# A fused attention and two-MLP kernel: the second chunk's loads, the weight splits and the first gate put in another order

## The chip, the cores and the metric

The kernel runs on one core of a Trainium2 chip. A core has five engines, each with an instruction queue of its own: TensorE (PE in the profile), VectorE (DVE), ScalarE (ACT), GpSimd (POOL) and SyncE (SP), which here only issues DMA transfers. They are ordered among each other by semaphores alone. The metric is the time of one execution on the device in microseconds; the kernel before takes 594.31 us (median of three, 594.15 to 594.68).

## The reference

Three stages in float32. First a recurrent attention over 768 positions, for 2 batches and 8 heads of 48 features:

```python
for t in range(S):
    cur = einsum('bhd,bhe->bhde', u[None] * kt, vt)
    y[:, :, t] = einsum('bhd,bhde->bhe', rt, state + cur)
    state = wt[:, :, :, None] * state + einsum('bhd,bhe->bhde', kt, vt)
```

`u` gives the present token another weight than the state has; that is the bonus product `u * k`. Then two MLPs on the 1536 resulting rows of 384 features, with 1536 hidden features each:

```python
xn = x / sqrt(mean(x * x) + 1e-6) * rms_g
x1 = (silu(xn @ w_gate) * (xn @ w_val)) @ w_out
x2 = ((x1 @ w_a) * (x1 @ w_b)) @ w_out2
```

## The kernel before, in words

**The work.** The sequence is cut into 6 chunks of 128 positions; a chunk of both batches is 256 columns. Attention inside a chunk goes by levels: 7 levels with L = 1, 2, 4, ... 64, each a product of keys and queries on TensorE into `a_ps` (`level`, L928 to L955), after which VectorE scales the queries (`update_r`, L741) and puts the products into place (`put_own`, `put_level`), and GpSimd scales the keys (`update_k`, L499) by products of decays that form a tree (`double_products`, L343; level 0 also has `own`, L915, with the bonus product `ku`). The last two levels and the diagonal blocks are copied by ScalarE (`put_wide` L556, `diag` L587). Then come the product with the values (`attend`), the state, the mean square, a Newton step for the inverse root (L825 to L827), the normalised rows and their split into two parts.

**Two parts per matrix.** TensorE works with a high and a low part of each operand and makes three products of them (`three`, L1063 to L1065). Activations and weights must be split: ScalarE writes the high part (`split_hi`, L540), VectorE or GpSimd the low part, raw minus high (`low_part`, L368). The 18 weight steps of the first MLP (768 columns each) are loaded into 6 slots, `raw_load(s)`: from step 6 on a load waits until the low part of step s-6 is written. Before, low parts 4, 5 and 12 to 17 are GpSimd's (`POOL_LO`), the others VectorE's.

**Order.** Chunk 0 runs alone (slots k = 0 to 35 of `attention(0, k)`). Then there are 9 items of 12 steps j: items 0 to 5 are the first MLP on chunk n, items 6 to 8 the second MLP. A step is a gate product g(j) into `g_ps`, a value product v(j) into `v_ps` and the down product d(j-1) into `o_ps`; between these three, item n has the slots 3j, 3j+1 and 3j+2 of the attention of chunk n+1. The dictionary `STEADY` (and `FIRST` for chunk 0) says in which slot a part of it stands; level li stands in slot 2·li. Every engine walks through the same steps in program order, so that what stands ahead in a queue and waits holds all that is behind it. g(j) waits for ScalarE's gated copy of g(j-1) (`gated_done`, L679), v(j) for VectorE's product `hid` (L883), d(j) for VectorE's low part of h (L893), which follows ScalarE's high part (L695).

**Chunk 1 in the queue of loads.** SyncE issues the loads in one order: raw weights 0 to 3, `v_first`, the scale column, v, raw weights 4 to 11, and only then w, r, k and v of chunk 1. The bonus product of chunk 1, `bonus_k(1)` (L627), stands on ScalarE in slot 33 of chunk 0 and waits for k; level 0 of chunk 1 (L915, slot 0 of item 0, between g(0) and v(0)) waits for it. `keep_warm` (L1106) issues products whose result nobody reads.

Of the kernel before, what the change touches and what calls it, by code (L numbers as in the profile page):

```python
# [45 lines left out]
NQ = S // C  # L46
# [20 lines left out]
FIRST = dict(diag=(9, 13), r_flat=(None, None), k_token=17, kt_copy=(19, 19), attend=16, evict=(17, 18),  # L67
             sums=(None, None), s_update=29, mean=18, inverse=20, newton=22, norm=24, split=25)
BONUS_AHEAD = 33

WARM_FIRST, WARM_LEVEL, WARM_TAIL, WARM_BETWEEN = 18, 3, 2, 10
# [34 lines left out]
EARLY_HI = {0: (0, 1, 2), 2: (3, 4), 4: (5,), 28: (6, 7), 29: (8,), 30: (9,)}  # L106
FIRST_HI = {0: (10,), 1: (11,), 2: (12,), 3: (13,), 4: (14,), 5: (15,), 6: (16,), 7: (17,)}

EARLY_LO = {11: (0, 1), 13: (2,), 14: (3,)}
POOL_LO = (4, 5, 12, 13, 14, 15, 16, 17)  # L110
POOL_EARLY = 2
FIRST_LO = {0: (6,), 1: (7,), 2: (8,), 3: (9,), 4: (10,), 5: (11,)}
# [24 lines left out]
def constant_columns():  # L137
# [7 lines left out]
    return np.concatenate(cols, 1).astype(np.float32)  # L145

# [8 lines left out]
def build(nc, r_t, k_t, w_t, v_s, v_first, u_col, g_col, shape_consts, wts1, wts2, out):  # L155
    ctx = ExitStack()
    with ctx:
# [212 lines left out]
        def wait_split(queue, n):  # L370

            if n in POOL_LO:
                queue.wait_ge(wlo_pool, POOL_LO.index(n) + 1)
            else:
                queue.wait_ge(wlo_done, n + 1 - len([z for z in POOL_LO if z < n]))


        @block.sync
        def _(sp):
# [58 lines left out]
            for q in range(NQ):  # L438
# [31 lines left out]
        def _(pool):  # L470
# [40 lines left out]
            for n in POOL_LO[:POOL_EARLY]:  # L511
                low_part(nc.gpsimd, pool, n).then_inc(wlo_pool, 1)
            for q in range(1, NQ):
                if q <= 2:
                    pool.wait_ge(wlo_pool, (POOL_EARLY, len(POOL_LO))[q - 1])
# [5 lines left out]
                if q == 1:  # L521
                    pool.wait_ge(k_upd, update_n(q, NL - 1, B - 1))
                    for n in POOL_LO[POOL_EARLY:]:
                        low_part(nc.gpsimd, pool, n).then_inc(wlo_pool, 1)
# [679 lines left out]
```

## Time and profile before

| | |
|---|---|
| median of three executions | 594.31 us |
| the profiled execution | 593.57 us |
| its span, first to last instruction | 591.6 us |
| mean granted TensorE clock | 0.980 |
| TensorE matmuls busy | 561.1 us (95%) |
| VectorE, ScalarE, GpSimd busy | 285.8, 245.1, 120.3 us |

The span is 1.97 us shorter than the execution that it was taken from. Times within the trace count from the start of the span. Busy time of TensorE includes products that wait for nothing but run at a low clock; a clock of 1.00 is 2.4 GHz, 0.50 is 1.2 GHz. An L number is a line of the kernel before.

### The profile page before, as it was taken

To read this page: it belongs to the slowest core of one execution; us is meant where nothing else is said; L and a number is where in the kernel's file an instruction comes from. 1 tells how busy PE (TensorE), PEld (TensorE's weight loads), DVE (VectorE), ACT (ScalarE), POOL (GpSimd) and SP (SyncE) were. 2 spreads that over 40 slices of the span, in tenths; PEclk is the share of its full clock that TensorE was granted. 3 is DMA by queue.
4 is the path that set the end of the run, shared out by engine and by line. 5 is a ranking of instruction groups with operands and counts; after the bars stand their busy time and mean duration, and the time that the engine had idled before them with its cause. 6 is when DMAs were issued, how large, how long until landed. Compare 5 with 4: busy or idle time off the path is not lost.

```text
span 591.6 us, 13948 instructions
## 1 busy us (share of the span) xinstructions
PE 561.1 (95%) x5984; PEld 493.5 (83%) x5984; DVE 285.8 (48%) x525; ACT 245.1 (41%) x533; POOL 120.3 (20%) x140
## 2 busy tenths in 40 slices
PE   7785998999999999999999999999999999999997
PEld 7575887989888988889889998888888888888885
DVE  6554947582777459456835477412232121322211
ACT  2563575346536551853465466322123222322222
POOL 6834654253037005502500000000000000000000
PEclk9796998999999999999999999999999999999999
DMA  7462242002110201110001900000001000010001
GB/s 202 171 186 60 82 128 76 31 5 60 34 33 3 67 28 34 42 53 3 3 1 30 425 35 2 0 1 0 1 1 54 0 1 0 1 54 0 1 0 53
DMA packets 10764, 29.03 MB, mean 49 GB/s; under 512 B 1776, under 2 KB 4688, under 8 KB 9936
## 3 DMA queue, kind: packets, MB, share of 16 engines
q1 hardware_dynamic: 10304, 27.57, 14.6%
q8 instruction: 47, 0.77, 0.5%
q10 hardware_dynamic: 400, 0.58, 0.4%
q14 instruction: 13, 0.11, 0.1%
HBM read 25.29 MB, written 2.36 MB: 47 GB/s over the span
## 4 chain that ended last, share of the span: by engine, by line
PE 70%; DVE 10%; ACT 6%; issue 5%; DMA 1%; POOL 0%; SPq 0%; ACTq 0%; DVEq 0%
PE g_ps L1063 7%; PE v_ps L1063 7%; PE g_ps L1064 7%; PE g_ps L1065 7%; PE v_ps L1065 7%; PE v_ps L1064 7%; PE o_ps L1069 5%; PE o_ps L1063 4%; PE o_ps L1064 4%; PE o_ps L1065 4%; PE o_ps L1070 3%; DVE arena L741 2%; DVE arena L805 2%; PE a_ps L945 2%; DVE diag L761 1%
## 5 line engine op out<-in xcount | busy, mean ns | idle before, releaser
L883 DVE TENSOR_TENSOR hid<-v_ps,hid 128x256 f32<-128x256 f32 (+1 forms) x108 | 55.4, 513 | 203.2 <-PE v_ps L1065 177.8
L695 ACT ACTIVATE h_both<-hid 128x256 fp32r<-128x256 f32 (+1 forms) x108 | 52.7, 488 | 168.7 <-DVE hid L883 168.3
L1063 PE MATMUL g_ps<-x_hi,w_hi 128*128 128x256 f32 (+1 forms) x324 | 105.3, 325 | 7.9 <-ACT hid L679 5.8
L1063 PE MATMUL v_ps<-x_hi,w_hi 128*128 128x256 f32 (+1 forms) x324 | 106.3, 328 | 0.0
L1064 PE MATMUL v_ps<-x_lo,w_hi 128*128 128x256 f32 (+1 forms) x324 | 103.8, 320 | 0.0
L1065 PE MATMUL v_ps<-x_hi,w_lo 128*128 128x256 f32 (+1 forms) x324 | 103.8, 320 | 0.0
L499 POOL TENSOR_TENSOR arena<-arena 112x256 f32<-112x256 f32 x82 | 82.3, 1017 | 105.1 <-PE a_ps L945 89.4
L1064 PE MATMUL g_ps<-x_lo,w_hi 128*128 128x256 f32 (+1 forms) x324 | 103.1, 318 | 0.0
L1065 PE MATMUL g_ps<-x_hi,w_lo 128*128 128x256 f32 (+1 forms) x324 | 103.1, 318 | 0.0
L679 ACT ACTIVATE hid<-g_ps 128x256 f32<-128x256 f32 (+1 forms) x108 | 49.0, 454 | 126.4 <-PE g_ps L1065 125.7
L893 DVE TENSOR_TENSOR h_both<-hid,h_both 128x256 fp32r<-128x256 f32 (+1 forms) x108 | 60.0, 556 | 50.1 <-ACT h_both L695 49.8
L1069 PE MATMUL o_ps<-h_both,w_hi 128*128 128x512 f32 x216 | 82.4, 411 | 0.3 <-DVE h_both L893 0.3
L741 DVE TENSOR_TENSOR arena<-arena 112x512 f32<-112x512 f32 x82 | 71.9, 884 | 9.7 <-PE a_ps L953 4.9
L1063 PEld LDWEIGHTS g_ps<-x_hi,w_hi 128*128 128x128 f32 x324 | 61.2, 189 | 18.3 <-issue 6.3
L1063 PEld LDWEIGHTS v_ps<-x_hi,w_hi 128*128 128x128 f32 x324 | 62.3, 192 | 5.9 <-issue 1.0
L1065 PEld LDWEIGHTS v_ps<-x_hi,w_lo 128*128 128x128 f32 x324 | 62.3, 192 | 4.2
L1064 PEld LDWEIGHTS v_ps<-x_lo,w_hi 128*128 128x128 f32 x324 | 62.4, 192 | 4.2
L1065 PEld LDWEIGHTS g_ps<-x_hi,w_lo 128*128 128x128 f32 x324 | 61.5, 190 | 4.2
L1064 PEld LDWEIGHTS g_ps<-x_lo,w_hi 128*128 128x128 f32 x324 | 61.3, 189 | 4.1
L1070 PE MATMUL o_ps<-h_both,w_lo 128*128 128x256 f32 x216 | 60.7, 281 | 0.0
L1069 PEld LDWEIGHTS o_ps<-h_both,w_hi 128*128 128x128 f32 x216 | 41.0, 190 | 8.4 <-issue 0.9
L1063 PE MATMUL o_ps<-h_both,w_hi 128*128 128x512 f32 x108 | 42.1, 390 | 0.2 <-DVE h_both L893 0.2
(97 smaller groups left out, 705.0 us busy)
## 6 DMA issues: line engine op xcount, KB each, us to landing
x<-wts SPq DMA_DIRECT2D x18, 384.0 KB, 3.6
arena<-wts SPq DMA_DIRECT2D x6, 1152.0 KB, 12.3
arena<-w_t SPq DMA_DIRECT2D x6, 448.0 KB, 4.5
arena<-r_t SPq DMA_DIRECT2D x12, 192.0 KB, 3.8
arena<-v_s SPq DMA_DIRECT2D x6, 384.0 KB, 3.2
arena<-k_t SPq DMA_DIRECT2D x5, 448.0 KB, 4.8
out<-x SPq DMA_DIRECT2D x4, 384.0 KB, 2.9
arena<-v_first SPq DMA_DIRECT2D x2, 384.0 KB, 6.6
```

The costliest lines, as they stand in the source:

```text
L499: nc.gpsimd.tensor_tensor(e, e, tot, ALU.mult).then_inc(k_upd, 1)
L679: nc.scalar.activation(hid[:, i % 2, 0:width(n)], g_ps[:, 0:width(n)], ACT.Copy if ITEMS[n][0] else ACT.Silu).then_inc(gated_done, 1)
L695: nc.scalar.activation(h_part(i, h_hi), hid[:, i % 2, 0:width(n)], ACT.Copy)\
L741: nc.vector.tensor_tensor(o, o, tot, ALU.mult).then_inc(r_upd, 1)
L805: nc.vector.reduce_sum(square_sum[0:ROWS, c * C:(c + 1) * C], squares.rearrange("p g t -> p t g"), axis=AX_X)\
L883: nc.vector.tensor_tensor(both, v_ps[:, 0:width(n)], both, ALU.mult).then_inc(hid_done, 1)
L893: nc.vector.tensor_tensor(h_part(i, h_lo), both, h_part(i, h_hi).bitcast(F32), ALU.subtract)\
L1063: nc.tensor.matmul(o, w_hi[w][:, f], hi, start=start, stop=False)
L1064: nc.tensor.matmul(o, w_hi[w][:, f], lo, start=False, stop=False)
L1065: return nc.tensor.matmul(o, w_lo[w][:, f], hi, start=False, stop=stop)
L1069: nc.tensor.matmul(o.rearrange("p (o t) -> p o t", o=2), w_hi[w][:, f], both, start=start, stop=False)
L1070: return nc.tensor.matmul(o[:, 0:N], w_lo[w][:, f], both[:, 0], start=False, stop=stop)
```

## The change

Seven edits, all in the first 112 us of the program:

- SyncE's order: `v_first` stands after raw load 1, then raw load 2 and the rest up to 5; w and r of chunk 1 come next, then raw loads 6 to 8, k, raw load 9, v, and raw loads 10 to 17. The two halves of `v_first` get a semaphore each.
- All 18 low parts are VectorE's. Ahead of item 0 stand 0 to 6 (0 to 4 in slot 13, 5 in slot 17, 6 in slot 19), then one in each of the steps 0 to 10 of item 0.
- High parts: 0 to 8 stand ahead of item 0, in slots 0, 2, 8, 14, 18 and 28 (before: 0 to 9, in 0, 2, 4 and 28 to 30), then one per step.
- Chunk 0: the diagonal copy of the second batch stands in slot 11, not 13.
- The attention of chunk 1 stands one slot later in item 0 (`place_of`), so that v(0) follows g(0) directly.
- `bonus_k(1)` stands on ScalarE right behind the first gated copy.
- `keep_warm`: 16 not 18 at the start, 8 not 10 ahead of item 0, none after the last level and after `attend` of chunk 0.

```diff
-FIRST = dict(diag=(9, 13), ...
+FIRST = dict(diag=(9, 11), ...
+LATER = 1
-WARM_FIRST, WARM_LEVEL, WARM_TAIL, WARM_BETWEEN = 18, 3, 2, 10
+WARM_FIRST, WARM_LEVEL, WARM_TAIL, WARM_BETWEEN = 16, 3, 0, 8
...
-EARLY_HI = {0: (0, 1, 2), 2: (3, 4), 4: (5,), 28: (6, 7), 29: (8,), 30: (9,)}
-EARLY_LO = {11: (0, 1), 13: (2,), 14: (3,)}
-POOL_LO = (4, 5, 12, 13, 14, 15, 16, 17)
+EARLY_HI = {0: (0, 1), 2: (2,), 8: (3,), 14: (4,), 18: (5, 6), 28: (7, 8)}
+EARLY_LO = {13: (0, 1, 2, 3, 4), 17: (5,), 19: (6,)}
+FIRST_HI = {j: (j + 9,) for j in range(NSTEPS - 9)}
+FIRST_LO = {j: (j + 7,) for j in range(NSTEPS - 7)}
...
+def place_of(n, k):
+
+    return k if n else k - LATER
...
-            for s in range(RAW_SLOTS - 2, 2 * RAW_SLOTS):
+            for s in range(3, RAW_SLOTS):
                 raw_load(s)
+            load_wr(1)
+            for s in range(RAW_SLOTS, RAW_SLOTS + 3):
+                raw_load(s)
+            load_k(1)
+            raw_load(RAW_SLOTS + 3)
+            load_v(1)
+            for s in range(RAW_SLOTS + 4, NSTEPS):
+                raw_load(s)
...
-                if k == BONUS_AHEAD and q < NQ - 1:
+                if k == BONUS_AHEAD and 0 < q < NQ - 1:
                     bonus_k(q + 1)
...
+                if i == 0:
+                    bonus_k(1)
                 if n + 1 < NQ:
-                    attention(n + 1, 3 * j)
+                    attention(n + 1, place_of(n, 3 * j))
...
-                    if q == 0:
+                    if q == 0 and li < NL - 1:
                         keep_warm(WARM_LEVEL)
```

**SyncE, from its first raw weight loads to the loads of chunk 2.** `x<-wts` is a raw load, `arena<-w_t`, `r_t`, `k_t` and `v_s` are loads of a chunk. Before:

```order
L424 DMA x<-wts 128x768 x4
L433 DMA arena<-v_first 128x768 x2
L434 DMA gcol<-g_col 128x3
L408 DMA arena<-v_s 128x768
L424 DMA x<-wts 128x768 x8
L387 DMA arena<-w_t 112x1024
L395 DMA arena<-r_t 48x1024 x2
L402 DMA arena<-k_t 112x1024
L408 DMA arena<-v_s 128x768
L424 DMA x<-wts 128x768 x6
```

and now:

```order
L424 DMA x<-wts 128x768 x2
L433 DMA arena<-v_first 128x768 x2
L424 DMA x<-wts 128x768
L435 DMA gcol<-g_col 128x3
L408 DMA arena<-v_s 128x768
L424 DMA x<-wts 128x768 x3
L387 DMA arena<-w_t 112x1024
L395 DMA arena<-r_t 48x1024 x2
L424 DMA x<-wts 128x768 x3
L402 DMA arena<-k_t 112x1024
L424 DMA x<-wts 128x768
L408 DMA arena<-v_s 128x768
L424 DMA x<-wts 128x768 x8
```

Chunk 1's w and r have moved ahead of raw loads 6 to 17, k behind three of these and v behind one more.

**ScalarE in steps 3 to 5 of item 0.** L679 (now L676) is the gated copy of a step, L695 (L694) the high part of h, L587 (L584) a diagonal copy of chunk 1 and L556 (L553) its last two levels. Before:

```order
L679 ACTIVATE hid<-g_ps 128x256
L587 ACTIVATE arena<-diag 32x8x32 x4
L695 ACTIVATE h_both<-hid 128x256
L556 ACTIVATE arena<-a_ps 32x2x2x32 x8
L587 ACTIVATE arena<-diag 32x8x32 x4
L540 ACTIVATE w_hi<-x 128x2x384
L679 ACTIVATE hid<-g_ps 128x256
L556 ACTIVATE arena<-a_ps 64x2x2x64 x4
L695 ACTIVATE h_both<-hid 128x256
L596 ACTIVATE arena<-arena 48x512 x4
L540 ACTIVATE w_hi<-x 128x768
L679 ACTIVATE hid<-g_ps 128x256
```

and now:

```order
L676 ACTIVATE hid<-g_ps 128x256
L694 ACTIVATE h_both<-hid 128x256
L584 ACTIVATE arena<-diag 32x8x32 x4
L553 ACTIVATE arena<-a_ps 32x2x2x32 x8
L537 ACTIVATE w_hi<-x 128x2x384
L676 ACTIVATE hid<-g_ps 128x256
L584 ACTIVATE arena<-diag 32x8x32 x4
L694 ACTIVATE h_both<-hid 128x256
L553 ACTIVATE arena<-a_ps 64x2x2x64 x4
L593 ACTIVATE arena<-arena 48x512 x4
L537 ACTIVATE w_hi<-x 128x2x384
L676 ACTIVATE hid<-g_ps 128x256
```

The first diagonal copy has moved from ahead of the high part of h(3) to behind it, the second from ahead of the gated copy of step 4 to behind it; the last level and the query copies (L596, now L593) stand behind h(4) as a whole.

## Rows read from the trace of the kernel before

**Rows 1.** Waits, 40 to 120 us: engine, line, total us, times, longest.

```profile
PE a_ps L915 <- ACT arena L627: 6.2, 1, 6.2
```

**Rows 2.** Windows bounded by g(0), v(1), g(6) and chunk 2's level 0.

```profile
core 0: us, PE busy (x) PEld busy (x) DVE busy (x) ACT busy (x) POOL busy (x), PEclk, DMA share, GB/s
41.78:57.12 15.34, 8.96 (x220) 8.08 (x221) 6.80 (x15) 6.47 (x12) 6.11 (x11) 0.67 0.40 100
57.12:81.43 24.31, 21.96 (x362) 18.88 (x360) 20.41 (x34) 15.96 (x38) 15.11 (x14) 1.00 0.24 71
81.43:111.85 30.42, 27.89 (x252) 25.83 (x252) 17.26 (x31) 15.59 (x34) 10.54 (x11) 0.94 0.30 84
```

**Rows 3.** The chain of waits, 20 to 60 us: start, us, what.

```profile
37.11 1.78 POOL w_lo L368
...
40.69 7.43 DMA arena<-k_t
...
48.15 1.71 ACT arena L627 x4
```

**Rows 4.** Timeline of TensorE, item 0: start, us, engine, line, shapes, [idle before].

```profile
41.78 0.36 PE L1063 MATMUL g_ps<-x_hi,w_hi 128*128 128x256 f32 x1 [1.60 <-DVE x_lo L847]
...
49.95 1.08 PE L915 MATMUL a_ps<-arena 112*32 112x64 f32 x32 [6.21 <-ACT arena L627]
...
52.72 0.58 PE L1063 MATMUL v_ps<-x_hi,w_hi 128*128 128x256 f32 x1
...
54.94 1.07 PE L945 MATMUL a_ps<-arena 112*32 112x32 f32 x64
...
57.12 0.28 PE L1063 MATMUL v_ps<-x_hi,w_hi 128*128 128x256 f32 x1
...
58.41 0.46 PE L945 MATMUL a_ps<-arena 112*32 112x32 f32 x32
```

**Rows 5.** Timeline of all engines at the end of chunk 0.

```profile
21.70 2.17 POOL L499 TENSOR_TENSOR arena<-arena 112x256 f32<-112x256 f32 x2 [0.85 <-PE a_ps L945]
...
24.29 3.89 POOL L499 TENSOR_TENSOR arena<-arena 112x256 f32<-112x256 f32 x2 [0.25 <-PE a_ps L953]
...
25.89 1.81 DVE L368 TENSOR_TENSOR w_lo<-x,w_hi 128x768 fp32r<-128x768 f32 x2
...
28.28 0.90 PE L953 MATMUL a_ps<-arena 112*64 112x128 f32 x8 [1.88 <-POOL arena L499]
...
30.01 1.69 ACT L587 ACTIVATE arena<-diag 32x256 f32<-32x256 f32 x4
...
34.19 0.49 ACT L566 ACTIVATE hid<-o_ps 128x384 f32<-128x384 f32 x1 [0.82 <-PE o_ps L1014]
...
36.94 0.42 DVE L820 TENSOR_SCALAR arena<-o_ps 128x256 f32<-128x256 f32 x1 [5.38 <-PE o_ps L1022]
...
37.84 1.32 DVE L825 SCALAR_TENSOR_TENSOR arena<-arena 128x256 f32<-128x256 f32 x1 [0.48 <-ACT arena L613]
```

**Rows 6.** The line of the low parts: duration ns minimum, median, maximum.

```profile
L368 DVE TENSOR_TENSOR w_lo<-x,w_hi x10: 943/946/1306, 25.9 to 83.0; 128x768 fp32r<-128x768 f32 x10
```

**Rows 7.** Timeline of ScalarE, steps 3 to 5 of item 0.

```profile
70.25 0.42 ACT L695 ACTIVATE h_both<-hid 128x256 fp32r<-128x256 f32 x1 [0.30 <-DVE hid L883]
...
74.54 0.85 ACT L540 ACTIVATE w_hi<-x 128x768 fp32r<-128x768 f32 x1
...
80.90 0.38 ACT L679 ACTIVATE hid<-g_ps 128x256 f32<-128x256 f32 x1
```

**Rows 8.** Timeline of VectorE in item 0.

```profile
56.02 0.71 DVE L893 TENSOR_TENSOR h_both<-hid,h_both 128x256 fp32r<-128x256 f32 x1 [0.48 <-ACT h_both L695]
...
69.80 0.41 DVE L883 TENSOR_TENSOR hid<-v_ps,hid 128x256 f32<-128x256 f32 x1
...
92.05 2.17 DVE L793 TENSOR_TENSOR arena<-arena 48x384 f32<-48x384 f32 x2
```

**Rows 9.** Timeline of VectorE, the state update one item later.

```profile
150.15 1.11 DVE L793 TENSOR_TENSOR arena<-arena 48x384 f32<-48x384 f32 x2
```

More of the change, by code:

```diff
@@ L66 @@
               sums=(19, 21), s_update=22, mean=22, inverse=23, newton=25, norm=27, split=28)
-FIRST = dict(diag=(9, 13), r_flat=(None, None), k_token=17, kt_copy=(19, 19), attend=16, evict=(17, 18),
+FIRST = dict(diag=(9, 11), r_flat=(None, None), k_token=17, kt_copy=(19, 19), attend=16, evict=(17, 18),
              sums=(None, None), s_update=29, mean=18, inverse=20, newton=22, norm=24, split=25)
 BONUS_AHEAD = 33
-WARM_FIRST, WARM_LEVEL, WARM_TAIL, WARM_BETWEEN = 18, 3, 2, 10
+LATER = 1
+WARM_FIRST, WARM_LEVEL, WARM_TAIL, WARM_BETWEEN = 16, 3, 0, 8
 CONSTS = C + T + NM * T // 2
@@ L226, in build @@
         v_in, u_in, g_in = sem("v_in"), sem("u_in"), sem("g_in")
-        v_first_in = sem("v_first_in")
+        v_first_in = [sem(f"v_first_in{part}") for part in range(2)]
         raw1_in = [sem(f"raw1_in{s}") for s in range(NSTEPS)]
         raw2_in = [sem(f"raw2_in{t}") for t in range(NSTEPS // 3)]
-        whi_done, wlo_done, wlo_pool = sem("whi_done"), sem("wlo_done"), sem("wlo_pool")
+        whi_done, wlo_done = sem("whi_done"), sem("wlo_done")
         tree_done, k_upd, ku_done = sem("tree_done"), sem("k_upd"), sem("ku_done")
@@ L370, in wait_split @@
         def wait_split(queue, n):
[L372 to L375, printed above, removed]
+            queue.wait_ge(wlo_done, n + 1)
         @block.sync
@@ L429, in _ @@
             sp.wait_ge(w_in, 16)
-            for s in range(RAW_SLOTS - 2):
-                raw_load(s)
+            raw_load(0)
+            raw_load(1)
             for part in range(2):
-                sp.dma_start(v_wide[part], v_first[:, part]).then_inc(v_first_in, 16)
+                sp.dma_start(v_wide[part], v_first[:, part]).then_inc(v_first_in[part], 16)
+            raw_load(2)
             sp.dma_start(gcol[:], g_col).then_inc(g_in, 16)
             load_v(0)
-            for s in range(RAW_SLOTS - 2, 2 * RAW_SLOTS):
+            for s in range(3, RAW_SLOTS):
                 raw_load(s)
-            for q in range(NQ):
+            load_wr(1)
[6 more added lines that the diff above has]
+                raw_load(s)
+            for q in range(1, NQ):
                 if q + 1 < NQ:
@@ L441, in _ @@
                     load_k(q + 1)
-                if q:
-                    repack(q)
+                repack(q)
                 if q + 1 < NQ:
                     load_v(q + 1)
-                if q == 0:
-                    for s in range(2 * RAW_SLOTS, NSTEPS):
-                        raw_load(s)
             sp.wait_ge(xlo_done, KD * NQ)
@@ L520, in _ @@
                             update_k(q, li, c)
[L521 to L524, printed above, removed]
         @block.scalar
@@ L697, in step @@
                 if n + 1 < NQ:
-                    attention(n + 1, 3 * j + 1)
-                    attention(n + 1, 3 * j + 2)
+                    attention(n + 1, place_of(n, 3 * j + 1))
+                    attention(n + 1, place_of(n, 3 * j + 2))
                 if n and j == 0:
@@ L876, in step @@
                 if n + 1 < NQ:
-                    attention(n + 1, 3 * j)
+                    attention(n + 1, place_of(n, 3 * j))
                 if 0 < n <= NQ and j == 1:
@@ L895, in step @@
                 if n + 1 < NQ:
-                    attention(n + 1, 3 * j + 2)
+                    attention(n + 1, place_of(n, 3 * j + 2))
                 if 0 < n <= NQ and j == 0:
@@ L1007, in first_attend @@
                 if c == 0:
-                    pe.wait_ge(v_first_in, 32)
+                    for part in range(2):
+                        pe.wait_ge(v_first_in[part], 16)
                 for k in range(KD):
@@ L1120, in step @@
                 if n + 1 < NQ:
-                    attention(n + 1, 3 * j)
+                    attention(n + 1, place_of(n, 3 * j))
                 if i:
@@ L1125, in step @@
                 if n + 1 < NQ:
-                    attention(n + 1, 3 * j + 1)
+                    attention(n + 1, place_of(n, 3 * j + 1))
                 if i:
@@ L1131, in step @@
                 if n + 1 < NQ:
-                    attention(n + 1, 3 * j + 2)
+                    attention(n + 1, place_of(n, 3 * j + 2))
             every_step(step)
```

10 lines of the change are left out of this document (1 added, 9 removed).

## The prediction

> **What bounds the kernel now.** I read the slices of the page first: TensorE is 90% busy or more from the eighth slice of forty to the last but one, and the change touches nothing after chunk 2's level 0. So I cut the stretch it touches into windows [rows 2]: A, from g(0) to v(1), 15.34 us with 8.96 busy at a granted clock of 0.67; B, up to g(6), 24.31 with 21.96 busy; C, up to chunk 2's level 0, 30.42 with 27.89 busy at 0.94. The waits name the large hole in A: level 0 of chunk 1 waits 6.2 us for ScalarE's bonus product [rows 1]. The chain leads on [rows 3]: that product starts as k lands, k is issued at 40.69 and takes 7.43 us, and SyncE reached it only when raw weights whose slots GpSimd frees (low part from 37.11) had gone. Behind the hole the clock is at 1.2 GHz: nine products of v(0) take 54.94 - 52.72 = 2.22 us, the nine of v(1) at 2.4 GHz 58.41 - 57.12 = 1.29 [rows 4]. A gate or value product at the lower level thus costs 0.93 more.
>
> **The end of chunk 0.** GpSimd's two key updates of level 5 take 3.89 us where those of level 4 take 2.17; VectorE's two low parts run from 25.89 for 1.81 beside the second one, and TensorE waits 1.88 us for it before level 6 of the second batch, at 28.28 [rows 5]. These low parts go behind level 6. With 2.17 the update ends at 26.5 and level 6 starts near 26.8, where ScalarE's copy of level 5 holds it: 1.5 earlier. (SBUF — State Buffer in the Trainium skill, section Who interferes with whom, says that VectorE with two SBUF inputs and a reading GpSimd instruction exclude each other for a whole instruction. The trace agrees, 3.89 against 2.17; by that rule the update would begin when the last query update ends, near 26.0, and end 0.1 later than I say.) The diagonal copy, 1.69 at 30.01, goes ahead of the last level's copies into time in which ScalarE waits, and no idle products stand between. So `attend` of both batches ends near 32.8, 1.3 earlier, the second square near 33.5 (was 34.68, from 34.19 + 0.49), and ms, two idle products fewer, near 35.2 instead of 36.94 [rows 5].
>
> But two splits have been put there. ScalarE has high parts 5 and 6, 0.85 each [rows 7], behind the squares: 33.5 + 1.7 = 35.2; VectorE has low part 6 (0.95, [rows 6]) ahead of the first step of the normalisation: 36.2, which takes the place of ms. The root's first Newton step took 1.32 beside a GpSimd low part, its neighbours of the same shape 0.42 [rows 5]; GpSimd now has the small ends of chunk 1's tree there, and I count 0.2 of 0.9 as won. g(0) then starts at 41.78 - 0.7 - 0.2 = 40.9. Bounds: 39.2, if both holds vanish; for the worse, raw 6 is issued behind w and r once low part 0 is done (28.5: level 6 at 26.8 + 0.7, then 0.95), and as slow as k in [rows 3] it would land at 36, high part 36.9, low part 37.9: g(0) at 42.6. I take a landing by 34.4, since the queue is empty when w is issued at 26.7.
>
> The other idle products cost nothing: the first 16 run before w is in, the last 8 end before g(0).
>
> **Window A.** w and r no longer wait for raw weights; k is issued when the keys of chunk 0 are transposed, near 33.8, and even at 7.43 it is in at 41.2. The bonus product stands behind the first gated copy. g(0) takes 1.95 (paced by the rows), until 42.85; ScalarE has high parts 7 and 8 in front (1.7, until 43.4), the gated copy 0.38 [rows 7] and the product 1.71 [rows 3]: 45.5. v(0) is done by 44.1, so TensorE waits 1.4 us, not 6.2. Level 0 took 52.72 - 49.95 = 2.77 at the lower clock; at the upper one 2.77 x 1.29 / 2.22 = 1.6, and I take 1.8. g(1) 1.2: v(1)'s place, behind g(1), is reached at 48.5, against 57.12. Level 1, which stood ahead of g(1), now follows it and belongs to B. So g(1) is done 8.6 us earlier, 0.9 of it won in chunk 0.
>
> **Window B.** Here some of it is given back. VectorE is nearly without a gap from 56.02 to the product of step 3, done at 70.21: 14.2 us [rows 8]. Its instructions are the same ones now (low parts 7 to 9 for 6 to 8), 0.5 of small waits go, and they start at 49.6: 63.3, 6.9 ahead. Then ScalarE takes over. Before, from the start of the high part of h(3) at 70.25 to the end of the fifth gated copy at 81.28 it needed 11.03 us [rows 7], with the first diagonal copy already behind it; shifted by a slot that copy (1.69, same shape as in [rows 5]) stands behind the high part. 63.3 + 0.1 + 11.03 + 1.69 = 76.1; with 0.4 for two levels that now wait for each other, g(6) starts at 76.6, against 81.43: 4.8 ahead, 3.8 of the 8.6 given back.
>
> **Window C.** Won: the state update's two scalings took 2.17 beside a low part on GpSimd and take 1.11 one item later [rows 8, 9], 1.06; the Newton step, by the nearest row 0.9; 2.0 of the 2.53 idle [rows 2], since the root, one slot later, no longer holds the gated copy that g(9) waits for; and the spell at the lower clock, 0.06 of 30.42 at twice the missing share, 3.6 us at half speed, worth 0.9 where TensorE is waited for. Lost: `attend` stands behind v(6), so the second sum of squares waits for the product of step 7, 1.2; low parts 14 to 17 are VectorE's, 4 x 0.95, half of them on its path ahead of d(10), 1.9; the bonus product of chunk 2 follows the high part of h(11), 0.4. 4.9 - 3.5 = 1.4 won; bounds -2 and +4.
>
> **The sum.** 4.8 + 1.4 = 6.2. Off this 1.0 for the clock: an idle time of 2.7 us now stands before g(0) and one of 2.3 before g(6); one group of nine paid for at 0.93 is my choice, bounds none and four. That leaves 5.2: the profiled execution, 593.57, would be 588.4. The median of the runs is 0.74 above the profiled one, so I say 589.1. Everything later has the same order; the 18 splits of the second MLP stay where they were.
>
> **Rivals.**
> 1. *Nothing is given back.* If levels and diagonal copies fall into gaps of ScalarE, B stays at 24.3 and the sum is 8.6 + 1.4 - 1.0 = 9.0: 585.3. For it speaks that TensorE has 2.35 of idle time in B before already; against it, VectorE's 20.41 busy of 24.31 [rows 2]. 0.20.
> 2. *The splits ahead of the root become the wait.* ScalarE passes high part 6 before the key copies and the root. With raw 6 landing at 37 to 39 g(0) starts at 43.5 to 45.5, 2.6 to 4.6 later than I say: 591.7 to 593.1. For it: k's 7.43 us with four loads in flight; against it, the empty queue. 0.15.
> 3. *The loads are not earlier.* k stands behind raw 6 to 8, which wait for low parts 0 to 2 on VectorE, and these for level 6. Should level 6 or the transposition come late enough for k to land at 48, the hole stays: 594.3, no change. The three are due by 30.3. 0.07.
> 4. *Slower: TensorE stays at the lower clock through item 0.* The hole of 6.2 us left A at a mean clock of 0.67 [rows 1, 2]; if the shorter ones now keep it at its lower level, every gate or value product costs 0.93. It decides from the seventh such group on (6.2 / 0.93); ten of the 24 would be 593.57 - 6.2 + 9.3, with the 0.74 on top 597.4. Against it: B had a clock of 1.00 with 10% idle. 0.08.
>
> **How the numbers follow.** The forecast has 0.50, its own range 587.3 to 591. This kernel's measurement can tell 0.2%, 1.2 us, from no change. Rivals 1 and 2 and the forecast are faster: 0.85. Same: 0.07. Slower: 0.08. For 8 in 10 the range leaves out the best half of rival 1 and the slow one: 585.8 to 592.9.
>
> **What would show it.** In the changed profile: the wait of level 0 for the bonus product at 1 to 2 us; level 6 of the second batch near 26.8; k issued near 34; g(0) near 41; the wait of g(6) for the gated copy at about 2.3, with no gap on ScalarE in steps 4 and 5; VectorE's state update near 2.2 us; d(10) waiting for the last low part. Wrong would be a clock of 0.5 for more than two groups, g(0) after 42.6, or B at 24 us.

## The result, and the profile after

The changed kernel takes 585.84 us (median of four executions, 584.79 to 587.03) against 594.49 (594.15 to 596.59) for the kernel before: a ratio of 0.9848, with a 95% interval of 0.9813 to 0.9882, 8.65 us faster. The forecast was 589.1, a gain of 5.2. The direction was right, the size was not, and 585.84 lies below the forecast's own range (587.3 to 591) and at the very foot of the wide one (585.8 to 592.9).

The profiled execution took 587.03, with a span of 585.2. From its page (first the span, then busy time, share and instructions of each engine):

```profile
span 585.2 us, 13911 instructions
PE 553.8 (95%) x5966; PEld 486.3 (83%) x5966; DVE 288.5 (49%) x533; ACT 245.1 (42%) x533; POOL 104.4 (18%) x132
```

TensorE is busy for 7.3 us less: 4.0 of it ahead of g(0), where 18 idle products went, 2.2 in A and 1.5 in C, where the same products ran at 1.2 GHz for a part of the time. The windows that answer to [rows 2], with the same ends (g(0), v(1), g(6), chunk 2's level 0); columns: stretch, its length, busy time of each engine, granted clock, DMA share, GB/s:

```profile
41.69:50.53 8.84, 6.77 (x219) 5.87 (x220) 6.18 (x15) 5.17 (x11) 3.01 (x4) 1.00 0.23 88
50.53:77.06 26.53, 22.03 (x368) 19.03 (x360) 19.14 (x35) 15.44 (x36) 9.98 (x11) 1.00 0.32 94
77.06:105.02 27.96, 26.41 (x252) 24.41 (x252) 18.76 (x36) 16.74 (x35) 3.74 (x7) 1.00 0.20 49
```

| | before | after | difference |
|---|---|---|---|
| up to g(0) | 41.78 | 41.69 | -0.09 |
| A, g(0) to v(1) | 15.34 | 8.84 | -6.50 |
| B, v(1) to g(6) | 24.31 | 26.53 | +2.22 |
| C, g(6) to chunk 2's level 0 | 30.42 | 27.96 | -2.46 |
| the rest of the span | 479.75 | 480.18 | +0.43 |

A does the same work in both kernels, level 1 of chunk 1 included: this level stands behind g(1) now, but still ahead of v(1).

TensorE's waits from 35 to 112 us (engine, line, what was waited for: us in total, times, longest):

```profile
PE g_ps L1063 <- ACT hid L676: 2.1, 1, 2.1
...
PE a_ps L914 <- issue: 1.2, 1, 1.2
```

Where [rows 1] had 6.2 us for the bonus product, level 0 of chunk 1 waits 1.2. And g(6) waits 2.1 for ScalarE's gated copy, where it waited 1.0. Four rows of the timelines show both mechanisms (start, duration, engine, line, operation, in brackets the idle time ahead and what ended it):

```profile
34.48 0.33 SPq L402 DMA_DIRECT2D arena<-k_t  x1
45.94 0.65 PE L914 MATMUL a_ps<-arena 112*32 112x64 f32 x32 [1.22 <-issue]
64.47 1.68 ACT L584 ACTIVATE arena<-diag 32x256 f32<-32x256 f32 x4
77.06 0.36 PE L1063 MATMUL g_ps<-x_hi,w_hi 128*128 128x256 f32 x1 [2.10 <-ACT hid L676]
```

k is issued at 34.48, where [rows 3] had 40.69, and the diagonal copy, 1.68, lies at 64.47 behind the high part of h(3). The same wait in the kernel before, and its longest one in C, at g(9), which is gone in the changed kernel:

```profile
81.43 0.36 PE L1063 MATMUL g_ps<-x_hi,w_hi 128*128 128x256 f32 x1 [1.02 <-ACT hid L679]
...
99.31 0.35 PE L1063 MATMUL g_ps<-x_hi,w_hi 128*128 128x256 f32 x1 [2.05 <-ACT hid L679]
```

**What hid a part of it.** The first stretch looks as if nothing had been won before g(0). The timeline of TensorE has the reason:

```profile
16.86 0.27 PE L944 MATMUL a_ps<-arena 112*32 112x32 f32 x8 [0.17 <-issue]
20.45 0.55 PE L944 MATMUL a_ps<-arena 112*32 112x32 f32 x24 [3.31 <-issue]
```

After 8 of the 32 products of level 3 TensorE stands still for 3.31 us and waits for nothing on another engine. The kernel before has the same hole, after 4 of the 32, with 1.68:

```profile
18.78 0.64 PE L945 MATMUL a_ps<-arena 112*32 112x32 f32 x28 [1.68 <-issue]
```

In both kernels 346 products and 347 weight loads lie ahead of it: the changed one has four idle products fewer at the start.

### The profile page after: what moved, and what is told of

Its sections match the earlier page's. It is cut to its first block, busy times and chain, and to the rows that moved or that the text cites. A ratio compares the mean times of both kernels' runs of the same rounds, so it can differ in the third digit from the quotient of the medians.

```text
span 585.2 us, 13911 instructions
## 1 busy us (share of the span) xinstructions
PE 553.8 (95%) x5966; PEld 486.3 (83%) x5966; DVE 288.5 (49%) x533; ACT 245.1 (42%) x533; POOL 104.4 (18%) x132
## 4 chain that ended last, share of the span: by engine, by line
PE 73%; DVE 12%; ACT 7%; issue 6%; POOL 1%; DMA 1%; SPq 0%; DVEq 0%; ACTq 0%
PE g_ps L1063 8%; PE v_ps L1063 7%; PE g_ps L1064 7%; PE g_ps L1065 7%; PE v_ps L1065 7%; PE v_ps L1064 7%; PE o_ps L1069 6%; PE o_ps L1063 4%; PE o_ps L1064 4%; PE o_ps L1065 4%; PE o_ps L1070 3%; PE a_ps L944 2%; DVE arena L740 2%; DVE diag L760 2%; DVE arena L804 2%
## 5 line engine op out<-in xcount | busy, mean ns | idle before, releaser
L694 ACT ACTIVATE h_both<-hid 128x256 fp32r<-128x256 f32 (+1 forms) x108 | 52.7, 488 | 166.1 <-DVE hid L882 165.8
L676 ACT ACTIVATE hid<-g_ps 128x256 f32<-128x256 f32 (+1 forms) x108 | 49.1, 454 | 127.9 <-PE g_ps L1065 127.3
L504 POOL TENSOR_TENSOR arena<-arena 112x256 f32<-112x256 f32 x82 | 79.9, 988 | 111.5 <-PE a_ps L944 95.0
```

What stands on the lines that cost most here:

```text
L504: nc.gpsimd.tensor_tensor(e, e, tot, ALU.mult).then_inc(k_upd, 1)
L676: nc.scalar.activation(hid[:, i % 2, 0:width(n)], g_ps[:, 0:width(n)], ACT.Copy if ITEMS[n][0] else ACT.Silu).then_inc(gated_done, 1)
L694: nc.scalar.activation(h_part(i, h_hi), hid[:, i % 2, 0:width(n)], ACT.Copy)\
```

## The experiments

The theory behind the first four: the order of the loads fills the hole of A; shifting the attention by a slot costs B; and TensorE's standstill means instructions that come late because weight loads fill the DMA. The rivals: the shift itself is what filled A, and the standstill is a matter of the program, not of traffic.

**a1: the changed kernel once more.** No edit.

> The changed kernel once more, nothing edited. In its profile TensorE stands still for 3.31 us in the middle of level 3 of chunk 0 with nothing to wait for (1.68 us in the profile of before), and its executions lie in two groups, 584.8 and 586.9 to 587.0. My theory: that standstill is what differs between the groups. Then the executions again lie at about 584.8 and 587, and a profile of 584.8 shows a standstill shorter by about 2 us and g(0) about 2 us earlier, near 39.7; one of 587 shows 3.3 us again. Rival: the 2 us lie behind g(0) (waits for loads, the clock in item 0); then g(0) is at 41.7 whatever the time.

Measured: ratio 0.9847 (0.9805 to 0.9889), 586.14, executions from 584.7 to 588.4. The profiled one took 584.7: standstills of 0.83 in level 3 and 1.03 in level 5, g(0) at 40.09, then 8.53, 26.48, 27.95 and 479.85. Everything behind g(0) is as in the first profile within 0.4; what differs is chunk 0, by 1.6. With a hole like that of before (1.86 against 1.68), g(0) comes 1.69 earlier: that is what the change wins there.

**a2: SyncE's order as before.**

```diff
-            for s in range(3, RAW_SLOTS):
+            for s in range(3, 2 * RAW_SLOTS):
                 raw_load(s)
-            load_wr(1)
-            for s in range(RAW_SLOTS, RAW_SLOTS + 3):
-                raw_load(s)
-            load_k(1)
...
```

> The changed kernel with SyncE's loads of chunk 1 behind raw weights 0 to 11 again, all else new. Theory, the order of the loads is what ends the hole: k is issued once low part 5 is written, near 38, lands near 46 to 47, level 0 of chunk 1 waits 4 to 5 us instead of 1.2, and with a spell at the lower clock behind it the kernel takes 588.5 to 591. Rival, the place of the bonus product and of level 0 alone do it: under 586.5.

Measured: 590.76, 0.9915 (0.9888 to 0.9942). SyncE's queue and TensorE's wait:

```profile
36.79 0.42 SPq L402 DMA_DIRECT2D arena<-k_t  x1
PE a_ps L910 <- issue: 5.9, 1, 5.9
```

The hole is back: A is 14.38. Against a1, taken beside it (586.14), the order is worth 4.6 us of the 8.65.

**a3: no shift by a slot.** `LATER = 0`.

> The changed kernel with the attention of chunk 1 in its old slots (LATER = 0). Theory, the shift costs ScalarE a diagonal copy (1.69 us) in steps 3 to 5 but lets v(0) run ahead of the wait for the bonus product (0.8 us net): window B, v(1) to g(6), falls from 28.1 to about 25 and A grows by 1 to 2; in all 0.5 to 1.5 us faster than the changed kernel. Rival, the shift is worth its place: 0.5 us or more slower.

Measured: 586.47, 0.9857 (0.9816 to 0.9898), no faster than the changed kernel. The two windows that answer to A and B:

```profile
39.94:51.62 11.68, 9.55 (x219) 8.64 (x220) 6.79 (x15) 5.01 (x10) 3.31 (x5) 0.56 0.19 73
51.62:75.92 24.30, 21.75 (x362) 18.83 (x360) 19.41 (x34) 15.95 (x38) 10.65 (x11) 1.00 0.29 85
```

B wins 2.2. A loses 2.8, nearly all of it in busy time: 9.55 for the same 219 matmuls that take 6.77 in the changed kernel, at a granted clock of 0.56, next to 1.2 GHz. Level 0, ahead of v(0) again, waits 2.1 for the bonus product. The clock falls within g(0), ahead of everything that the shift moves, and stays low up to g(1). It falls in A in b5, c1, d2 and e1 too, which have the shift; but there it comes back sooner (0.81 over A), and A is 9.05 to 9.11. So the price of the shift is real and so is its gain, and in this one profile the gain is that the spell at the lower clock is shorter. Why it is shorter stays open. C is 28.71, 0.75 longer, since g(9) waits 1.44 here and not at all in the changed kernel. In the medians of a1 and a3 all this leaves no difference.

**a4: raw loads 3 to 5 only after level 3 of chunk 0.** `sp.wait_ge(lev_done, level_n(0, 3, B - 1))` ahead of them.

> The changed kernel, but SyncE issues raw loads 3 to 5 only after level 3 of chunk 0, so that the DMA engines are no longer full at 17 to 20 us. Theory, TensorE's standstill in level 3 is its instructions being late behind those loads: it shrinks from 3.3 us to under 1, g(0) is 2 us or more earlier and the time under 584.5. Rival, it has nothing to do with the loads: standstill of 1.7 to 3.3 us as before and the time unchanged or, with high part 3 late, up to 1 us longer.

Measured: 589.81 (0.9896, 0.986 to 0.993); neither was met. The standstill stayed, 1.97, and ScalarE waited for raw 3:

```profile
23.87 0.84 ACT L538 ACTIVATE w_hi<-x 128x768 fp32r<-128x768 f32 x1 [6.76 <-DMA x<-wts]
```

This put g(0) at 44.67. From 9 to 17 us the data queue still used 84.5% of the DMA engines, so the run does not decide on the standstill; b4 does.

**b4: no raw loads before level 3.** The same wait ahead of raw load 0.

> The changed kernel, but SyncE issues nothing from raw load 0 on before level 3 of chunk 0 is done, so that no data moves between 8.3 us and that point; only the standstill is of interest. It comes in every profile in level 3 after 8 of 32 products, 4 in the kernel before, whose start has four more instructions, so it sits at a fixed number of instructions. Theory, the next block of instructions is fetched through the DMA engines and is late behind the loads of raw weights and v_first: standstill under 0.5 us. Rival, the fetch is late by itself: 1 us or more again. The time of the kernel will be several us longer, since the weights come late.

Measured (one execution): 596.01, with g(0) at 49.59 since every weight is late. But TensorE's timeline in this kernel:

```profile
19.59 0.46 PE L945 MATMUL a_ps<-arena 112*32 112x32 f32 x32 [0.43 <-POOL arena L505]
...
23.83 0.31 PE L953 MATMUL a_ps<-arena 112*32 112x64 f32 x6 [1.58 <-issue]
```

No standstill in level 3, and one in level 5, when the postponed loads run. At the same instruction a1 had its second one. The places are counted: in all 17 profiles with a standstill in level 3, 693 of TensorE's products and weight loads lie ahead of it; 945 lie ahead of the ones in level 5 (a1, b4), and 441 ahead of one in level 2 (d2, 1.56). These are 252 apart, 256 with the waits in TensorE's queue. The traces also show what came late. The page lists packets of a kind "instruction"; queue 8 has 47 of 16 KB for TensorE's 11,932 matmuls and weight loads. The DMA view of 0.1 us, from 18.1 in the changed kernel (queue, kind: packets, MB, share of 16 engines):

```profile
q1 hardware_dynamic: 14, 0.04, 92.6%
q8 instruction: 1, 0.02, 58.0%
```

58% of 16 times 0.1 us is 0.93: the packet that starts here ends at 19.06, and TensorE goes on at 20.45. From 9 to 19 us the data queue had used nearly everything:

```profile
q1 hardware_dynamic: 1251, 3.05, 90.8%
q8 instruction: 1, 0.02, 0.6%
```

In b4, where no data moved from 9 to 15 us, the same packet starts at 14.81 (0.1 us from 14.8):

```profile
q8 instruction: 1, 0.02, 57.5%
```

| kernel | packet moved | TensorE goes on | after its end |
|---|---|---|---|
| b4 | 14.81 to 15.73 | no standstill | |
| a1 | 16.06 to 16.99 | 18.43 | 1.44 |
| before | 16.42 to 17.34 | 18.78 | 1.44 |
| a3 | 16.72 to 17.61 | 19.11 | 1.50 |
| a2 | 17.28 to 18.23 | 19.65 | 1.42 |
| after | 18.13 to 19.06 | 20.45 | 1.39 |

In all 17 profiles with a standstill in level 3, TensorE goes on 1.25 to 1.53 us behind the end of a packet of queue 8 (in a1 and b4 also in level 5: packets end at 22.52 and 22.41, work goes on at 23.89 and 23.83; in d2 also in level 2: 12.60 and 13.86). So the standstill is a late instruction packet. That data holds it up rests on b4, one execution, in which the loads moved away and the packet came at 14.81, and on the standstill that came back with the loads. (Runtime: NRT & Kernel Launch in the Trainium skill, section Instruction fetch mechanics, says that the sequencer fetches blocks of 16 KiB, 256 instructions, through its own DMA queue, at a cost mostly hidden. The trace agrees on the block and not on the cost: 0.6 to 3.3 us of standstill here, where loads keep the DMA engines busy.) Why the packet comes at 16 in one execution of a program and at 18 in the next is open: which data packets are ahead of it, no view shows.

**b2: high parts 5, 6 and low parts 5, 6 behind the root.** This is rival 2 taken away.

```diff
-EARLY_HI = {0: (0, 1), 2: (2,), 8: (3,), 14: (4,), 18: (5, 6), 28: (7, 8)}
-EARLY_LO = {13: (0, 1, 2, 3, 4), 17: (5,), 19: (6,)}
+EARLY_HI = {0: (0, 1), 2: (2,), 8: (3,), 14: (4,), 28: (5, 6, 7, 8)}
+EARLY_LO = {13: (0, 1, 2, 3, 4), 29: (5, 6)}
```

> The changed kernel with high and low parts 5 and 6 moved behind the normalisation of chunk 0 (slots 28 and 29). In the fast profile of the changed kernel ScalarE stood 2.06 us for raw load 6 ahead of the key copies, and VectorE's low part 6 ended at 35.9, when the first step of the root began. Theory, this is the wait that took the place of the one removed: the root begins as soon as ms is there, g(0) comes 1 to 2.5 us earlier for the same standstill in level 3, and two more high and low parts in front of the first gate give 0.5 to 1.5 back; 0.3 to 1.5 us faster in all. Rival, the four splits in one place ahead of g(0)'s gated copy cost ScalarE 1.7 us on the path of the bonus product: no faster, or up to 1 us slower, with level 0 of chunk 1 waiting 3 us instead of 1.2.

Measured: 586.46, 0.9856 (0.9838 to 0.9874). g(0) did come at 38.71, with a standstill of 1.94; in a1 ScalarE stood before these splits and waited for raw 6:

```profile
34.09 0.84 ACT L537 ACTIVATE w_hi<-x 128x768 fp32r<-128x768 f32 x1 [2.06 <-DMA x<-wts]
```

So rival 2's mechanism was at work, with 1.4 instead of 2.6 to 4.6. But what b2 wins it gives back at once: level 0 waits 2.7 for the bonus product, which stands behind more high parts, A is 10.85 with a clock of 0.84, and C is 29.43.

**b5: low parts 12 to 17 on GpSimd again.** `FIRST_LO = {j: (j + 7,) for j in range(5)}`, `POOL_LO = (12, 13, 14, 15, 16, 17)`, in item 1 as before.

> The changed kernel with low parts 12 to 17 on GpSimd again, behind chunk 1's levels, as before the change. Theory, they shut VectorE out while both read: the first scaling of the state takes 2.17 us again and the Newton steps are longer, but VectorE has six low parts fewer in steps 5 to 10, and the wait of d(10) for the last low part (0.7 us) goes: window C, g(6) to chunk 2's level 0, between 27.5 and 29.5, within 1 us of the changed kernel. Rival, the low parts on GpSimd are what made C long before: C goes back to 30 or more and the kernel is 2 us or more slower.

Measured: 588.32, 0.9894 (0.9877 to 0.991), 2.2 to 2.5 slower than the changed kernel. VectorE's scalings of the state and the second product of the root's Newton step in chunk 1, b5 and then the changed kernel:

```profile
90.06 2.66 DVE L802 TENSOR_TENSOR arena<-arena 48x384 f32<-48x384 f32 x2
...
96.07 2.09 DVE L835 TENSOR_TENSOR arena<-arena 128x256 f32<-128x256 f32 x1
```

```profile
89.00 1.11 DVE L792 TENSOR_TENSOR arena<-arena 48x384 f32<-48x384 f32 x2
...
94.32 0.43 DVE L825 TENSOR_TENSOR arena<-arena 128x256 f32<-128x256 f32 x1
```

With the clock at 1.00 in both, C is 28.96 against 27.96: 1.0 us is the net price there of GpSimd beside VectorE, with VectorE's low parts fewer by six. The rest of the 2.2 to 2.5 is not in C. In this profile g(0), less its standstill, comes 1.6 later (42.60 - 2.62 against 41.69 - 3.31), in a chunk that the edit leaves alone.

**c1: chunk 1's diagonal copies one slot earlier.** `dict(STEADY, diag=(8, 10))` for chunk 1.

> The changed kernel with chunk 1's diagonal copies one slot earlier (8 and 10), so that they stand on ScalarE where they stood before the change: ahead of the high part of h(3) and behind the last levels' copies. Theory, these copies are what the shift gave back: B, v(1) to g(6), falls from 26.5 to 25 or less, the wait of g(6) from 2.1 to under 1 us, and the kernel is 1 to 2 us faster. Rival, the give-back is the levels' own lag behind VectorE, and the copy now waits for the mask and holds h(3): B stays at 26 to 27 and the time within 0.5 us.

Measured: 587.39, 0.9874 (0.9852 to 0.9897), no gain. B is 25.73, only 0.8 less; g(6) still waits 1.9, and a spell at the lower clock behind that wait makes C 29.40. The copy was one of two things in ScalarE's way; e1 takes the other.

**d4: the kernel before with the new order of loads alone.**

> The kernel before with nothing but the new order of SyncE's loads (and the two semaphores of v_first that it needs). Low parts 4 and 5 stay on GpSimd, the bonus product stays in slot 33 of chunk 0, behind high parts 6 to 9, and level 0 between g(0) and v(0). Theory, the order is worth what the bonus product then waits less: k is in by 42, the product starts when high part 9 is written, near 45.6, level 0 near 47.4 instead of 49.95, and part of the slow clock behind it goes: 590.5 to 592.5, that is a third of the whole gain; the rest needs the bonus product, the shift and the low parts. Rival, the order alone brings nearly all: under 588.5. The other rival, low parts 4 and 5 on GpSimd keep the queue shut and nothing changes: 594 or more.

Measured: 590.11, 0.9913 (0.9881 to 0.9944), a little under what was expected. Level 0 still waits 3.0, and A is 12.01. Put in alone the order wins 4.9 against the kernel before beside it (595.00); taken out alone (a2) it loses 4.6. It is half of the gain.

**d2: the bonus product back in slot 33 of chunk 0.** The condition `0 < q` and `if i == 0: bonus_k(1)` go.

> The changed kernel with the bonus product of chunk 1 back in slot 33 of chunk 0, ahead of the first gated copy. Theory, it is 1.7 us long and only changes places with the gated copy of 0.4: level 0 starts 0.3 us earlier, v(0) runs beside, hid(0) is 1.3 us later and still ahead of level 0's masks, so the time stays within 1 us. Rival, the place behind the gate is worth 1.5 us or more, since hid(0) is late for v(1).

Measured: 587.13, 0.9864 (0.9824 to 0.9904). A is 9.11 and B 26.41, within 0.3 of the changed kernel, and the intervals of the two ratios overlap: with k in early, the place of the product makes no difference that these runs can tell.

**d3: the idle products back.** `WARM_FIRST, WARM_LEVEL, WARM_TAIL, WARM_BETWEEN = 18, 3, 2, 10`, and after every level.

> The changed kernel with all idle products of before (18 at the start, 3 behind the last level, 2 behind attend, 10 ahead of item 0). Theory, they cost 0.4 to 0.6 us behind attend and nothing elsewhere, and the standstill in level 3 comes after 4 of 32 products again, since it sits at a fixed number of instructions: 0 to 1 us slower. Rival, they keep the clock at its upper level before g(0) and in item 0 and pay for themselves: faster, with a clock of 1.00 in all of A, B and C.

Measured: 586.57, 0.9859 (0.9832 to 0.9886): no difference by this. The standstill moves with the instructions: it comes after 4 of the 32 products again. The third row is `attend`, which begins 5.58 us behind the start of level 5 (23.86 here, 25.10 in the changed kernel, 23.52 in the kernel before), as in the changed kernel (30.69 - 25.10 = 5.59), though six idle products stand in front of it again.

```profile
16.95 0.26 PE L944 MATMUL a_ps<-arena 112*32 112x32 f32 x4 [0.17 <-issue]
19.11 0.64 PE L944 MATMUL a_ps<-arena 112*32 112x32 f32 x28 [1.91 <-issue]
...
29.44 1.53 PE L1014 MATMUL y_ps<-arena 128*64 128x128 f32 x24 [0.90 <-ACT arena L553]
```

**d1: low parts 0 and 1 back in slot 11.** `EARLY_LO = {11: (0, 1), 13: (2, 3, 4), 17: (5,), 19: (6,)}`. It tests my price for the end of chunk 0: 1.3 for a key update freed from VectorE's low parts.

> The changed kernel with low parts 0 and 1 back in slot 11, ahead of level 6 of chunk 0. Theory, GpSimd's second key update of level 5 is shut out by them again and takes about 2.8 us instead of 1.1, level 6 of the second batch starts 2.5 us behind that of the first instead of 1.1, and attend begins 1 to 1.5 us later against the end of level 5. Rival, ScalarE's copies hold level 6 anyway (it waits 0.48 us for them now), so that the update's length is hidden: less than 0.5 us later.

Measured (one execution): 587.76. The rows of the last key updates and the second batch's last level:

```profile
23.93 3.89 POOL L504 TENSOR_TENSOR arena<-arena 112x256 f32<-112x256 f32 x2 [0.20 <-PE a_ps L952]
27.92 0.66 PE L952 MATMUL a_ps<-arena 112*64 112x128 f32 x8 [2.03 <-POOL arena L504]
28.79 1.53 PE L1014 MATMUL y_ps<-arena 128*64 128x128 f32 x24 [0.21 <-ACT arena L553]
```

The update takes 3.89 again, just as in [rows 5], and level 6 waits 2.03 for it. Yet `attend` starts 5.58 us behind the start of level 5 (23.21 in this trace), as in d3 and in the changed kernel. The update's delay lies beside ScalarE's copy, for which `attend` waits 1.76 in the changed kernel. In the kernel before, `attend` comes 30.69 - 23.52 = 7.17 behind level 5, since the slow update and the six idle products stood there one behind the other. Put back alone, each hides behind the copy; no run puts back both. (SBUF — State Buffer in the Trainium skill, section Who interferes with whom, says that a VectorE instruction with two inputs in SBUF contends with a GpSimd instruction that reads SBUF. The trace agrees on the duration, 3.89 against 2.17, and `attend` does not notice it.) g(0), less its standstill, is at 40.35 and so 2.0 later than in the changed kernel, but the wait in front of it is another one: ScalarE waits for raw 6 ahead of the key copies, 3.06 where the changed kernel's first profile has 0.46 and a1 2.06.

```profile
35.97 0.84 ACT L537 ACTIVATE w_hi<-x 128x768 fp32r<-128x768 f32 x1 [3.06 <-DMA x<-wts]
```

**f3: the diagonal copy back in slot 13.** `FIRST = dict(diag=(9, 13), ...`

> The changed kernel with the diagonal copy of chunk 0's second batch back in slot 13, behind the last level's copies. From the start of level 5 to the start of attend the kernel before took 7.17 us, the changed one 5.59, and 5.58 with the key update slow again. Theory, the idle products in front of attend are what is gone (1.65 us at the lower clock), and the copy in slot 13 only holds the second batch: 4 to 5 us to the start of attend, attend of the second batch waits for the copy, and g(0) within 0.5 us of the changed kernel for the same standstill. Rival, the copy's place is the gain: g(0) 1 us or more later.

Measured: 587.22, 0.9868 (0.9844 to 0.9892). Less its standstill (2.25), g(0) is at 38.45; the changed kernel's is at 41.69 - 3.31 = 38.38. The first batch's `attend` comes sooner and the second's waits 1.10 for the copy:

```profile
27.91 1.53 PE L1014 MATMUL y_ps<-arena 128*64 128x128 f32 x24
30.54 1.53 PE L1014 MATMUL o_ps<-arena 128*64 128x128 f32 x24 [1.10 <-ACT arena L584]
```

So this is not the gain either. Then what is? Between level 5 and `attend` the kernel before has this (x0's trace), and the changed one that:

```profile
28.94 1.45 PE L1106 MATMUL g_ps<-ones 128*128 128x128 f32 x6
30.32 2.63 PE L1014 MATMUL y_ps<-arena 128*64 128x128 f32 x24
```

```profile
30.69 1.53 PE L1014 MATMUL y_ps<-arena 128*64 128x128 f32 x24 [1.76 <-ACT arena L553]
```

But g(0) does not get what `attend` wins. The next rows are VectorE's in the changed kernel: low parts 5 and 6, the root's first step, and the Newton step that took 1.32 in [rows 5]:

```profile
34.83 2.99 DVE L371 TENSOR_TENSOR w_lo<-x,w_hi 128x768 fp32r<-128x768 f32 x2 [0.92 <-ACT w_hi L537]
37.75 0.41 DVE L819 TENSOR_SCALAR arena<-o_ps 128x256 f32<-128x256 f32 x1
38.64 0.43 DVE L824 SCALAR_TENSOR_TENSOR arena<-arena 128x256 f32<-128x256 f32 x1 [0.48 <-ACT arena L610]
```

Counted from the start of level 5, where the standstill is over, the root's first step comes at 37.75 - 25.10 = 12.65 and came at 36.94 - 23.52 = 13.42: 0.77 won. From there g(0) follows after 3.94 where it took 4.84: 0.90 won, and the Newton step alone is shorter by 0.89. That makes 1.67, and a1 said 1.69. In d3 and f3 the two stretches are 12.65 and 3.93, 12.71 and 3.94, so neither the idle products nor the diagonal copy cost anything there: low part 6 comes last. The mean square itself is ready at 34.97 + 0.83 = 35.80, 10.70 behind level 5 and 2.7 sooner than before; low part 6 takes 1.95 of that back.

**x0: the kernel before, profiled again.**

> The kernel before, nothing edited, with a second profile. Theory, its executions (593.5 to 597.9 so far) differ by TensorE's standstill in level 3 of chunk 0 and by spells at the lower clock, and its first profile, 593.57 with a standstill of 1.68 us, was of a quick one. Then a profile of a time T shows windows A, B and C of 15.3, 24.3 and 30.4 within 0.5 (or one 1.5 longer, for a spell) and the rest of T - 593.6 as a later g(0). Rival, the windows themselves differ by more, for waits on loads.

Measured: 594.44, 0.999 (0.9972 to 1.0009), executions from 592.3 to 595.5. The standstill is 1.62 (1.68) and g(0) at 41.90, so the time is not there. Its A is 16.68 where the first profile had 15.34:

```profile
41.90:58.58 16.68, 8.93 (x220) 8.23 (x220) 6.50 (x15) 6.48 (x12) 6.01 (x11) 0.59 0.46 102
```

TensorE's busy time is the same (8.93, 8.96), so it is not the clock either, 0.59 for 0.67. Level 0 waits 7.6 for the bonus product and not 6.2: k, issued at 40.82, took 9.18 us and not 7.43. That is the rival: the windows themselves differ, for a load. The program's executions spread over some 3 us here and over 5.7 in all that were taken (592.2 to 597.9). Between two profiles of one program the difference lay in the instruction packet (the changed kernel and a1) or in one load (these two).

**e1 and e2: g(6) no longer waits.** Among what stands on ScalarE between the high part of h(4) and the gated copy that g(6) waits for are the query copy of the second batch and a high part of weights. e1 moves both behind the gated copy; e2 moves the diagonal copies of chunk 1 too.

```diff
-FIRST_HI = {j: (j + 9,) for j in range(NSTEPS - 9)}
+FIRST_HI = {0: (9,), 1: (10,), 2: (11,), 3: (12,), 5: (13, 14), 6: (15,), 7: (16,), 8: (17,)}
...
-            return STEADY if q else FIRST
+            return dict(STEADY, diag=(8, 10), r_flat=(13, 14)) if q == 1 else STEADY if q else FIRST
```

(e1 without `diag=(8, 10)`.)

> The changed kernel with two pieces of ScalarE's work moved behind the gated copy that g(6) waits for: the second batch's copy of the queries (1.3 us) and high part 13 (0.85 us). Theory, ScalarE's queue is what g(6) waits for: the wait falls from 2.1 us to under 0.3, window B from 26.5 to 24.6 or less, no spell at the lower clock follows in C (27.9 to 28.4), and the kernel is 2 to 3 us faster than the changed one, 583.0 to 584.5. Rival, the work only moves: C grows by as much as B falls, since attend waits for the query copy, and the time stays within 0.7 us.

> As e1_short_wait_g6, and chunk 1's diagonal copies in slots 8 and 10 as in c1_diag_ahead, where B fell by 0.8. Theory, with the queue behind h(3) shorter by 1.69 us as well, d(3) and level 6 start earlier, B is 0.5 to 1 us below that of e1, and this is the fastest kernel: 582.5 to 584. Rival, with the wait of g(6) gone the diagonal copies no longer bound B, and e2 equals e1 within 0.4 us.

Measured: e1 583.61, 0.981 (0.9786 to 0.9835); e2 582.54, 0.9794 (0.9767 to 0.9821). B of e1, then B and C of e2:

```profile
48.84:73.16 24.32, 22.14 (x368) 19.06 (x360) 18.97 (x35) 13.43 (x34) 9.75 (x11) 1.00 0.26 72
...
48.45:72.13 23.68, 21.64 (x367) 18.98 (x360) 18.62 (x35) 13.66 (x34) 9.41 (x11) 1.00 0.25 70
72.13:100.01 27.88, 26.33 (x253) 24.34 (x252) 19.07 (x36) 18.45 (x38) 5.06 (x7) 1.00 0.29 79
```

With the wait of g(6) gone B falls from 26.53 to 24.32 in e1, which is the kernel before's 24.31, and to 23.68 in e2; C stays at 27.9 with a clock of 1.00. All five executions of e1 (582.5 to 584.7) lie below all eight of the changed kernel (584.7 to 588.4), by the medians 2.2 us; e2's median is 3.3 below, while its difference from e1 is within the spread. So what B gave back was ScalarE's order in steps 3 to 5 and not a price of the shift as such.

## Why the prediction came out as it did

The forecast had the direction and the main path right and the size wrong: 5.2 us were forecast and 8.65 came. By its own steps, profile against profile (593.57 and 587.03):

- **What bounds A, and that the order of loads fills it:** right. k was forecast to be issued near 34 and was at 34.48; level 0 waits 1.2 (1.4). From g(0) to the end of g(1) 7.3 us pass (7.6). a2 and d4 show that the order does it. (Level 1 was booked under B; it still stands ahead of v(1), in A. g(6) is not touched by that.)
- **Given back in B:** right in place and size. ScalarE, from 64.15 to the end of the gated copy at 76.91, takes 12.76 (12.82); g(6) waits 2.1 (2.3) and starts at 77.06 (76.6). 3.7 of the 8.1 ahead at g(1) are given back (3.8 of 8.6). Rival 1, nothing given back, fell; e1 shows that it could have been had.
- **The end of chunk 0, 0.9:** this step failed: the term is 1.67 (a1: 1.69), and the sum lacked another one beside it. The way to the root's first step was right in size, 0.77 for 0.7, but by luck: the mean square is ready 2.7 earlier (1.74), and low part 6 holds the root for 1.95 (1.0). The mis-sized term is the Newton step, of whose 0.9 I counted 0.2; all of it came, although GpSimd's tree still ran beside it. In the first profile the whole 1.67 shows as 0.09, because TensorE stood still 1.63 longer in level 3, for an instruction packet that no term of the sum stood for. [rows 4] begin with item 0, and I never asked what a hole in chunk 0 was that no engine ended.
- **C, 1.4:** too small, 2.46. The scalings came out as forecast, 2.17 to 1.11; b5 puts the low parts' move off GpSimd at 1.0 net, scalings, Newton step and VectorE's extra low parts together. The clock was mis-sized: TensorE's busy time fell by 27.89 - 26.41 = 1.48, for which I had 0.9; the spell that C had stood behind the wait of 2.05 at g(9) and went with it. The other 0.98 is idle time, 1.55 where [rows 2] had 2.53; I had booked 4.0 of gains besides the clock against 3.5 of losses, 0.5 net; of the losses, the wait of a down product for the last low part is 0.71 where 1.9 was booked.
- **The clock, -1.0:** not due in either profile of the changed kernel, where A, B and C have 1.00. It was not an empty fear: of the ten other profiles in which g(6) waits 1.9 to 2.1 (a2, a4, b2, b4, b5, c1, d1, d2, d3, f3), nine have C at 0.94 or 0.95 and 29.4 to 29.5 us long instead of 27.95. The price is 1.5 where it falls due, and what decides in which execution it does is open: the changed kernel's eight executions have mean clocks from 0.985 to 0.994.
- **From the profiled execution to the median, +0.74:** this step failed too, and cost the most. Before, the profiled execution was among the quicker ones; after, it was the slowest of four (587.03 for a median of 585.84). The forecast for the profiled one, 588.4, is off by 1.4; the carried 0.74 is really -1.19, and that is the other 1.9 of 3.3. The longer standstill, 1.63, would be most of it, if the executions near 584.8 have a1's; only a1 was profiled.

The other rivals: rival 2, the splits ahead of the root, was true in kind (b2: 1.4) and hidden in the sum; its upper time was added up wrongly, 589.1 + 4.6 is 593.7 and not 593.1; rival 3 fell with k at 34.48; rival 4 fell for this kernel, and a3, with A at 0.56, shows what it would look like: without the shift A ran at the lower clock in the one profile and paid 2.8 for it.

## What to carry to other kernels

A load that a stage waits for is looked up in the queue's order first: here two waits that do not belong to it stood in front. Ahead of a forecast, ask what sets the holes that no engine ended, and take executions of the same program apart before carrying a difference of less than 1 us from one to the other. Where two delays stand one behind the other, put both back before calling either harmless (d1, d3). When a bound moves to another engine, read that engine's queue between its last two deadlines: two pieces of work behind the deadline instead of ahead of it were worth 2.2 us (e1).

## What was not expected of the hardware

- TensorE can wait for its own instructions. A 16 KB packet that shares the DMA engines with weight loads (90.8% busy from 9 to 19 us) came up to 3.3 us later than with no loads beside it, and the engine went on 1.25 to 1.53 us behind its end. The place is fixed by the count of instructions (693 products and weight loads in 17 profiles), the length is not.
- One load can differ by 1.7 us between two executions of one program: k took 7.43 and 9.18 us in the two profiles of the kernel before, and A was 1.34 longer. Raw 6 held ScalarE for 0.46 and 2.06 us in the two profiles of the changed kernel.
- A wait of 2 us may cost or not cost a spell at 1.2 GHz. Behind g(6), with a wait of 1.9 to 2.1, it did in 9 of 12 profiles, 1.5 us each; behind g(9), with 2.04 to 2.05, in all three that have that wait (before, x0, d4). With the wait of g(6) gone (e1, e2), C had none in either profile.
